# Vector-engine transposes placed at fewer spots, token weights loaded one head pair earlier, and a different warm-up, in a fused attention and MLP kernel

### What is the reference?

```python
def _attn_ref(q, k, v):                      # (2, 8, 768, 64) each
    block, window = (32, 16)
    k_sum = k.reshape(B, H, nb, block, D).max(axis=3)
    v_sum = v.reshape(B, H, nb, block, D).mean(axis=3)
    scores_l = scale * np.matmul(q, k.transpose(0, 1, 3, 2))
    mask_l = np.abs(pos[:, None] - pos[None, :]) < window
    scores_s = scale * np.einsum('bhsd,bhnd->bhsn', q, k_sum) + np.log(block)
    scores_all = np.concatenate([np.where(mask_l, scores_l, -1e9), scores_s], axis=-1)
    a = softmax(scores_all)
    return np.matmul(a, np.concatenate([v, v_sum], axis=2))

def _moe_ref(x, w_tok1, w_tok2, w_ch1, w_ch2):   # x (2, 768, 512); 256 and 1536 hidden
    h = np.maximum(x.transpose(0, 2, 1) @ w_tok1, 0.0) @ w_tok2
    u = x + h.transpose(0, 2, 1)
    return u + np.maximum(u @ w_ch1, 0.0) @ w_ch2

def _moe2_ref(x, g_ln, w_ch1, w_ch2):            # 2048 hidden
    xn = (x - mu) / np.sqrt(var + 1e-06) * g_ln
    return x + np.maximum(xn @ w_ch1, 0.0) @ w_ch2
```

### Which lines change?

- `TURNS` has four spots in a pair instead of seven: the transposes between the products 4, 5 and 6 are gone. For the input of group 2, the pairs 8 to 11 have 5, 12, 12 and 3 transposes, where they had 7, 15, 10 and 0. The other groups have what they had.
- The token weights are loaded, rounded and split one head pair earlier (pairs 0 to 3 instead of 1 to 4, and ScalarE's part at tile 4 instead of 3), and their load is issued ahead of the loads of keys, queries and values in its round.
- GpSimd sums the values of a head pair ahead of its first split of results instead of after it.
- VectorE normalises the first three tiles at tile 2 and after that takes the block sums of head pair 1, and TensorE turns these sums at tile 4 instead of 5.
- ScalarE makes the last two of six normalised rows after the first `hidden` part instead of before.
- The warm-up is 11 bf16 matmuls of 512 columns and 6 fp32r ones of 256 instead of 13 bf16 ones, with one small VectorE copy.

```diff
-WARM = 13
+WARM = 11
+WARM_R = 6
-SPOTS = 7
-TURNS = ((), *((2, 2, 0, 0, 0, 0, 4),) * 4, ()), \
-    ((), (), (0, 0, 0, 0, 1, 1, 5), (3, 2, 2, 1, 1, 1, 5), (3, 2, 2, 1, 1, 1, 0), ()), \
-    ((), (), (), (), (2, 2, 1, 0, 0, 0, 5), (2, 2, 2, 0, 0, 0, 5), (2, 2, 2, 0, 0, 0, 5), ()), \
+TURNS = ((), (2, 2, 0, 4), (2, 2, 0, 4), (2, 2, 0, 4), (2, 2, 0, 4), ()), \
+    ((), (), (0, 0, 0, 5), (3, 2, 2, 5), (3, 2, 2, 5), (3, 0, 0, 0)), \
+    ((), (), (), (), (2, 2, 1, 5), (2, 2, 2, 5), (2, 2, 2, 5), ()), \
     ((),) * 8
-def means_at(r):
-    return MEANS_AT + 1 if r == 0 else MEANS_AT
...
@@ sync, the loads of the attention stage
             for r in range(NPAIR):
                 if r + 2 < NPAIR:
                     load_turned(r + 2)
+                if r < TOK_CH:
+                    load_tok(r)
                 if r in (TOK_CH, TOK_CH + 1):
                     load_up(r - TOK_CH)
                 if r + KB < NPAIR:
...
                 if r + 2 < NPAIR:
                     load_v(r + 2)
-                if r < TOK_CH:
-                    load_tok(r)
@@ gpsimd, the attention stage
                 if r + 1 < NPAIR:
                     spread_keys(r + 1)
-                if r + 1 < NPAIR:
-                    split_x(2 * r)
                 if r + 2 < NPAIR:
                     sum_values(r + 2)
                 if r + 1 < NPAIR:
-                    if 0 < r <= TOK_CH:
-                        tok_low_part(r - 1)
+                    split_x(2 * r)
+                    if r < TOK_CH:
+                        tok_low_part(r)
                     split_x(2 * r + 1)
@@ tensor
-                    k, at = divmod(n - 2, NT)
-                    if at == means_at(k):
-                        pe.wait_ge(mean_copied, 2 * (k + 2))
+                    if (n - 2) % NT == MEANS_AT:
+                        pe.wait_ge(mean_copied, 2 * ((n - 2) // NT + 2))
...
             for _ in range(WARM):
                 mm(mix_bank[:], warm[:, 0:P], warm[:], True, True)
+            pe.wait_ge(warm_ready, 2)
+            for _ in range(WARM_R):
+                mm(mix_bank[:, 0:2 * P], warm_r[:, 0:P], warm_r[:], True, True)
@@ scalar
                 if scaled:
-                    for i in range(2, NT):
-                        normed(g - 1, i)
+                    normed(g - 1, 2)
+                    normed(g - 1, 3)
                 act.wait_ge(up_done, 7 * q + 3)
...
                     high_down(q)
+                if scaled:
+                    normed(g - 1, 4)
+                    normed(g - 1, 5)
...
-                if 0 < r <= TOK_CH and t == 3:
-                    tok_high_part(r - 1)
+                if 0 <= r < TOK_CH and t == 4:
+                    tok_high_part(r)
@@ vector
                 add_c(q, 0, 4, u3)
-                turns(q, 3)
...
                 add_c(q, 1, 5, u3)
-                turns(q, 4)
...
                 add_c(q, 2, 6, u2)
-                turns(q, 5)
...
-                turns(q, 6)
+                turns(q, 3)
...
-                if n == 2:
-                    sum_first_values(1)
-                if n == 3:
-                    normalise(0)
-                if n % GT == GT - 1 and n > 2:
+                if n % GT == GT - 1:
                     normalise(n // GT)
                 if t in (0, 1) and r + 1 < NPAIR:
                     key_maxima(r + 1, t)
+                if n == 2:
+                    sum_first_values(1)
```

More of the change, by code:

```diff
@@ L95, in turns_of @@
     g, j = group_of(q)
-    counts = [n for pair in TURNS[g] for n in (pair or (0,) * SPOTS)]
-    lo = sum(counts[:SPOTS * j + spot])
-    return [(g + 1, i) for i in range(lo, lo + counts[SPOTS * j + spot])]
+    counts = [n for pair in TURNS[g] for n in (pair or (0,) * 4)]
+    lo = sum(counts[:4 * j + spot])
+    return [(g + 1, i) for i in range(lo, lo + counts[4 * j + spot])]
 def is_made(q):
@@ L148, in build @@
             v_sum = sb(a, "v_sum", [P, KB, P])
+            warm_r = sb(a, "warm_r", [P, 2 * P], F32R)
             v_first = sb(a, "v_first", [P, DVE_SUMS, NSUM])
@@ L179, in build @@
         acc_bank, up_bank = bank[0:6], bank[6:8]
-        mean_cols = slice(3 * P, 4 * P)
+        mean_at = slice(3 * P, 4 * P)
         ld_mask = sem("ld_mask")
@@ L670, in turn @@
                     pe.wait_ge(turned_copied, n - 1)
-                    k, at = divmod(n - 2, NT)
-                    if at == means_at(k):
-                        pe.wait_ge(mean_copied, 2 * (k + 2))
+                    if (n - 2) % NT == MEANS_AT:
+                        pe.wait_ge(mean_copied, 2 * ((n - 2) // NT + 2))
                 tb, pr = turn_bank[n % 2], probs[:, n % 2]
-                if t == means_at(r) and r + 1 < NPAIR:
-                    turn_sums(r + 1, tb[:, mean_cols])
+                if t == MEANS_AT and r + 1 < NPAIR:
+                    turn_sums(r + 1, tb[:, mean_at])
                 nc.tensor.transpose(tb[:, 0:P], pr[:, 0:P], ident[:])
@@ L715, in mix_first_batch @@
                     if i == 0:
-                        pe.wait_ge(tok_split, 2)
+                        pe.wait_ge(tok_split, TOK_CH)
                         pe.wait_ge(x_low, 2 * PAIRS - 1)
@@ L725, in mix_first_batch @@
                     if t == 0:
-                        pe.wait_ge(tok_split, TOK_CH)
                         pe.wait_ge(h_low, 2)
@@ L759, in _ @@
                 if n == 0:
-                    turn_sums(0, mix_bank[:, mean_cols])
+                    turn_sums(0, mix_bank[:, mean_at])
                 weigh(n)
@@ L1294, in pair @@
                     row_moments(1)
-                turns(q, 6)
+                turns(q, 3)
             nc.vector.memset(warm[:], 0.0).then_inc(warm_ready, 1)
             nc.vector.memset(k_sb[0:64, 0, 1], 0.0).then_inc(dve_clear, 1)
+            dve.wait_ge(warm_ready, 1)
+            nc.vector.tensor_copy(warm_r[:], warm[:, 0:2 * P]).then_inc(warm_ready, 1)
             for i in range(2):
```

### What does the profiler show before the change?

How to read it: one execution, slowest core, us unless ns; L and a number is a source line. 1 busy time by engine, 2 the same in 40 slices (tenths; PEclk the granted TensorE clock), 3 DMA queues, 4 the chain that set the end, 5 groups by cost and what they waited for, 6 DMA issues and landing times.

```text
span 572.2 us, 8215 instructions
## 1 busy us (share of the span) xinstructions
PE 560.9 (98%) x2901; PEld 490.7 (86%) x2901; DVE 351.4 (61%) x749; ACT 225.8 (39%) x418; POOL 245.1 (43%) x243
## 2 busy tenths in 40 slices
PE   7979999999999999999999999999999999999997
PEld 3767888889988888989888888889898989888986
DVE  5856556496776666648964774468865644444444
ACT  5778675573233243252236333533334211222220
POOL 4466874328544485071149953884459000000000
PEclk9999999999999999999999999999999999999999
DMA  8987840073655374434516284455274444334602
GB/s 255 257 209 213 213 144 12 1 276 137 231 200 155 135 301 166 165 130 166 165 38 202 45 318 161 136 197 202 121 294 166 166 166 140 131 125 150 227 1 110
DMA packets 21952, 94.81 MB, mean 166 GB/s; under 512 B 2344, under 2 KB 2472, under 8 KB 18328
## 3 DMA queue, kind: packets, MB, share of 16 engines
q1 hardware_dynamic: 21544, 93.62, 49.4%
q10 hardware_dynamic: 368, 0.67, 0.4%
HBM read 65.45 MB, written 28.84 MB: 165 GB/s over the span
## 4 chain that ended last, share of the span: by engine, by line
PE 80%; POOL 7%; DVE 5%; DMA 3%; issue 3%; SPq 0%; ACT 0%; ACTq 0%; POOLq 0%; DVEq 0%
PE bank L634 78%; DVE raw_in L1200 3%; POOL in_t L561 2%; DMA v_turned<-v_t 2%; DMA mask_sb<-mask 1%; POOL v_tree L449 1%; DVE hidden L1157 1%; PE bank L677 1%; POOL tok_w L472 1%; DVE bank L1165 1%; PE bank L679 1%; PE bank L678 1%; POOL up_even L502 1%; PE bank L739 0%; POOL up_odd L502 0%
## 5 line engine op out<-in xcount | busy, mean ns | idle before, releaser
L634 PE MATMUL bank<-down_w,hidden 128*128 128x512 f32 x1008 | 264.0, 394 | 0.0
L634 PEld LDWEIGHTS bank<-down_w,hidden 128*128 128x128 f32 x1008 | 186.5, 188 | 27.0
L971 ACT ACTIVATE hidden<-bank 128x384 fp32r<-128x384 f32 x112 | 55.0, 491 | 262.7 <-DVE bank L1165 195.8
L634 PE MATMUL bank<-in_t,up_odd 128*128 128x384 f32 x588 | 118.7, 336 | 0.1
L634 PE MATMUL bank<-in_t,up_even 128*128 128x384 f32 x588 | 118.6, 336 | 0.0
L634 PEld LDWEIGHTS bank<-in_t,up_odd 128*128 128x128 f32 x588 | 105.3, 188 | 9.4 <-POOL up_odd L502 0.5
L634 PEld LDWEIGHTS bank<-in_t,up_even 128*128 128x128 f32 x588 | 105.3, 188 | 9.1 <-DVE hidden L1157 0.3
L1157 DVE SCALAR_TENSOR_TENSOR hidden<-bank,hidden 128x384 fp32r<-128x384 f32 x112 | 62.5, 558 | 69.3 <-ACT hidden L971 68.7
L1165 DVE TENSOR_TENSOR bank<-bank,u 128x384 f32<-128x384 f32 x84 | 47.4, 565 | 19.4 <-PE bank L634 14.8
L1104 DVE CUSTOM_DVE_ANT_0 neg_scores<-bank,mask_sb 128x182 f32<-128x182 f32 x96 | 29.4, 344 | 27.5 <-PE bank L634 18.0
L634 PE MATMUL bank<-k_sb,q_sb 128*128 128x364 f32 x96 | 38.4, 485 | 4.4 <-POOL k_sb L437 4.0
(11 more groups left out here) (97 smaller groups left out, 624.2 us busy)
## 6 DMA issues: line engine op xcount, KB each, us to landing
raw_down<-w_ch SPq DMA_DIRECT2D x28, 512.0 KB, 3.7
up_kept<-up_even SPq DMA_DIRECT2D x7, 1792.0 KB, 8.6
up_kept<-up_odd SPq DMA_DIRECT2D x7, 1792.0 KB, 8.4
up_even<-up_kept SPq DMA_DIRECT2D x7, 1792.0 KB, 7.3
up_odd<-up_kept SPq DMA_DIRECT2D x7, 1792.0 KB, 7.2
raw_up<-w_ch SPq DMA_DIRECT2D x14, 512.0 KB, 4.6
k_sb<-k_w SPq DMA_DIRECT2D x15, 273.0 KB, 8.7
v_own<-v_w SPq DMA_DIRECT2D x8, 390.0 KB, 5.9
```

Source lines behind the costliest of these rows:

```text
L634: return nc.tensor.matmul(dst, lhs, rhs, start=start, stop=stop, skip_group_check=True)
L971: nc.scalar.activation(hidden[:, q % 2, f, 0, h * HN:(h + 1) * HN], src, ACT.Relu).then_inc(hid_high, 1)
```

### How long did it take before?

| | |
|---|---|
| time, median of 3 (range) | 573.67 us (572.94 to 574.0) |
| profiled execution: its time, its span | 574.0 us, 572.2 us |
| TensorE (PE) busy | 560.9 us, 98% |
| VectorE (DVE) busy | 351.4 us, 61% |
| GpSimd (POOL) busy | 245.1 us, 43% |
| ScalarE (ACT) busy | 225.8 us, 39% |
| granted TensorE clock, all 40 slices | 9 tenths or more |
| share of the DMA engines in use, 10 to 30 us | 1.01 to 1.04 |

### What was predicted before the run?

The prediction took TensorE, busy 560.9 of 572.2 us, to bound the kernel. It summed 573.7 + 5.9 (input of group 2) + 0.7 (start) = 580.3 us, range 577 to 583.5.

### Faster or slower?

Change in run time: +0.98%.

The changed kernel took 580.11 us (median of four, 578.11 to 581.44) against 573.84 for the kernel before: a ratio of 1.0098, 95% interval 1.0072 to 1.0125, so 0.7 to 1.3% slower. Its profiled execution took 578.03 us, near the bottom of its own spread, with a span of 576.2 us, 4.0 more than before.

What follows compares the result with a forecast made beforehand.

Steps and rivals of the forecast that it cites:

- The delay: Input of group 2: eight transposes left behind pair 10's last hidden part end at about 299.8 us, 5.9 us later.
- No slack: GpSimd's chain from group 2's sums to pair 13's weights: ready at 327.02 us, taken up by TensorE at 327.07.
- Where the wait would show: TensorE at group 2's input: some 3.5 us of waiting at pair 12's opening, the rest at pair 13, 5.9 in all.
- The start: Start of the kernel: a new stall for token weights, less later key waits that go; net about 0.7 us lost.
- a stall of some 4 us: At the start: ScalarE, and with it TensorE, stand still some 4 us for the first token weights.
- later waits of 1.6 and 1.3 us: TensorE's later waits for keys, said to go because later token loads no longer block the load queue.
- GpSimd's extra work: At the start: 3.4 us more for GpSimd between the block values and the next spread, most under the same stall.
- The weights' landing: At the start: first token weights, asked for at about 19 us, land at about 25 us behind the block values.
- The warm-up and the row scaling: The changed warm-up matmuls and ScalarE's moved row scaling: put at zero.
- The other groups' transposes: Transposes for the inputs of groups other than group 2: put at zero.
- The case for no loss: Start loses all 4.9 us of waits, group 2's delay costs only some 4: about 572.9 us; chance of faster 0.04.

### Why was the prediction right?

**The main cause.** The change ended the last of the 32 transposes of group 2's input 5.9 us later, and GpSimd's chain behind them had no slack against TensorE. With nothing but these transposes moved the kernel took 579.71 us against 573.80 (0.67 to 1.22% more); the whole change took 580.11 against 573.84. With everything but the transposes changed it took 574.19. With the late transposes, and GpSimd's work behind them 6.4 us shorter, it took 575.50.

**The delay, forecast as 5.9 us.** It was worked out from the places of eight transposes: five behind the last hidden part of pair 10, one addition, three in pair 11. Counted from VectorE's addition in pair 10, GpSimd could start on the sums behind them after 11.24 us instead of 5.30, 5.94 later. With the transposes moved alone, the way from VectorE's addition in pair 10 to TensorE's pair 13 took 44.16 us instead of 38.37, 5.79 longer, and in the whole change 5.86. This is the term that carried the sum.

**No slack, forecast from one pair of numbers.** Before, GpSimd finished the weights of pair 13 at 327.02 us and TensorE took them up at 327.07, though TensorE's waits listed nothing there. The trace holds a second sign that was not used: TensorE's first two products of pair 13 started 1.99 us apart (325.08 and 327.07), those of pair 12 only 1.74 (309.40 and 311.14), so TensorE already stood some 0.25 us for these weights. A delay of 2.2 us should then cost 2.2, and it did: with three transposes moved to the end of pair 10, GpSimd started 2.18 us later, TensorE's pair 13 came 2.14 us later, and the time grew by 2.5 (576.35 against 573.80, interval 0.9 to 3.6 us). Nor is the number of spots the cost: TensorE waited for nothing in pair 11 there, and with all the late transposes but the shortened chain it waited for GpSimd once and for VectorE nowhere from 290 to 345 us.

**Where the wait would show, forecast as 3.5 us before pair 12 and the rest before pair 13.** Pair 12 had some slack: before, GpSimd wrote the first low part by 306.91 us and TensorE took it up at 309.40, so 2.5 of the 5.9 us were hidden there. The wait was 3.19 us. The rest showed as little at pair 13, 0.78 us in the changed kernel and 0.49 with the late transposes alone, because TensorE ran slower in between: in the latter the granted clock was 0.57 from 313 to 317 us, and 15 matmuls ran where 19 ran at full clock. That is the 1.2 GHz level for most of the stretch. When 14 matmuls on zeros filled the idle stretch, the clock stayed at 1.00, the waits at pair 13 grew to 1.73 us, and pair 13 came at the same distance, 44.19 us. So idle time had only been exchanged for slow matmuls. The Trainium skill, page "TensorE: Matmul & The Clock Gate", section "What's actually happening", says that the clock has just two levels, 1.2 and 2.4 GHz, and falls when the engine has been idle; the trace agrees (0.50 from 311 to 313 us in the changed kernel, right after 3.19 us without a matmul).

**The start, forecast as 0.7 us lost.** This term was small and is not settled. Nor does 0.7 follow from the amounts given for it: a stall of some 4 us less later waits of 1.6 and 1.3 us leaves 1.1, and GpSimd's extra work was not priced. The mechanisms were in the trace: ScalarE stopped for the token weights (1.17 us in one profile, 3.02 in another), and the later waits for spread keys went, or shrank to one of 0.5 us. But the stop of TensorE was forecast as some 4 us and was 1.12 us in the changed kernel and 2.98 with the old transposes. The weights' landing was estimated well (about 25 us; ScalarE could use them at 24.07 and 25.66), but ScalarE came to need them at 22.9 and 22.6 us, not at about 19. One reason is an earlier wait of TensorE, 1.77 us for the block sums that VectorE now makes after normalising, which was not forecast at all. With everything but the transposes changed, the ratio to the kernel before was 0.9995, from 0.27% below to 0.16% above, which holds both +0.7 us and the -1.5 us that a comparison of the two profiles suggests. The four executions of that kernel with a mean clock of 0.999 or 1.000 averaged 572.4 us, the 26 such ones of the kernel before 573.2: a hint, not a proof, that the start gains where the clock holds. So the sign of this term may be wrong.

**The sum.** 573.7 + 5.9 + 0.7 gave 580.3 us; measured were 580.11, and the parts alone gave 5.9 and 0.4. That the forecast came within 0.2 us is luck: the interval of the measured loss is 4.1 to 7.2 us, the median of all 21 executions is 579.49, and the 0.7 us is not confirmed. The 5.9 us is what the experiments bear out. The warm-up and the row scaling were put at zero. They were not tried one by one, but they and the new queue order together are inside the interval of the rest, 0.27% below to 0.16% above. The other groups' transposes are zero by construction: their counts at the three removed spots were nil.

**The case for no loss.** It needed all 4.9 us of the start's waits to go and only some 4 us of the group's delay to be paid (573.7 - 4.9 + 4 is 572.8, where 572.9 was written). Neither came: 3.4 us of waits stayed at the start, and the delay was paid whole. It shrank where GpSimd had less to do behind the transposes, which the change doesn't bring about.

### What carries over to other kernels?

An engine that is 43% busy can set the time: follow what it hands to the bound engine, and compare when it finished with when that was taken up. A hand-over 0.05 us apart, behind a chain that works without a pause, left no slack here, even though the list of waits was empty, and every microsecond by which the chain's first input came later was paid. Compare two profiles by distances between landmarks around the place in question, and don't price a noisy stage from one execution of each.

### What was not expected of the hardware?

- The start makes executions of one and the same kernel differ. Of the 40 executions of the kernel before that were timed beside the experiments, 26 had a mean granted clock of 0.999 or 1.000 and a median of 573.2 us, and 14 had 0.991 to 0.997 and a median of 575.9. In the four profiles with such a dip at the start it lies between 25 and 40 us, behind idle stretches of TensorE, and ScalarE had waited 2.48 to 3.11 us for the first token weights to land; in the three profiles without one it had waited 1.17 to 2.41. Of 21 executions of the changed kernel none was above 0.997; its one profile, at 0.997, has its only dip behind pair 12's wait; 9 at 0.997 averaged 578.4 us, 10 at 0.994 averaged 580.3, and the two at 0.993 averaged 578.8, which breaks the order. That the second dip is the start's was not shown execution by execution.
- One of GpSimd's sums took 2.72 us where its neighbours of the same shape took 1.86. In the kernel with the late transposes alone, GpSimd's rows and then VectorE's:

```profile
301.46 2.72 POOL L516 TENSOR_TENSOR t_in<-raw_in 128x768 f32<-128x768 f32 x1
304.26 1.85 POOL L518 TENSOR_TENSOR t_in<-raw_in,t_in 128x768 f32<-128x768 f32 x1
...
301.15 1.31 DVE L1075 TENSOR_TENSOR down_w<-raw_down,down_w 128x1024 fp32r<-128x1024 f32 x1
```

  The slow one began while VectorE subtracted two operands in SBUF (301.15 to 302.46 us). The Trainium skill, page "SBUF — State Buffer", section "SBUF: two separate sides", says that such an operation of VectorE and one of GpSimd exclude each other at a shared port. The trace agrees: the sum ends 0.87 us late, where a full wait for the subtraction would make 1.00. No run here took that subtraction away, but it is no part of the loss. In the kernel before, two operations of this chain are 0.86 us longer than their like (3.27 us at 301.71, and 1.60 at 318.55), both under this subtraction of VectorE.
